# Clustered attention and two MLPs: the q rows of the cluster mask of two heads written by ScalarE, and the second MLP's coefficients prepared four heads later

**Profiler page.** How to read it: one execution, slowest core, us unless ns; L and a number is a source line. 1 busy time by engine, 2 the same in 40 slices (tenths; PEclk the granted TensorE clock), 3 DMA queues, 4 the chain that set the end, 5 groups by cost and what they waited for, 6 DMA issues and landing times.

```text
span 772.3 us, 11285 instructions
## 1 busy us (share of the span) xinstructions
PE 764.5 (99%) x3750; PEld 659.7 (85%) x3750; DVE 535.4 (69%) x800; ACT 465.2 (60%) x722; POOL 294.4 (38%) x330
## 2 busy tenths in 40 slices
PE   8999999999999999999999999999999999999998
PEld 5898999999999888888888888888888888888886
DVE  6788878878875544353343534379988798879886
ACT  4776777878887110121111332388988888888886
POOL 7886988988883798000000355420000000000000
PEclk9999999999999999999999999999999999999999
DMA  8645374473422333000000243310000100010001
GB/s 246 182 118 152 106 201 128 120 198 107 109 81 76 92 94 109 1 0 0 0 0 0 69 123 95 96 29 1 0 2 1 54 0 0 0 54 1 1 0 55
DMA packets 30312, 52.16 MB, mean 68 GB/s; under 512 B 9182, under 2 KB 11323, under 8 KB 30267
## 3 DMA queue, kind: packets, MB, share of 16 engines
q1 hardware_dynamic: 30266, 51.59, 23.6%
HBM read 29.40 MB, written 3.19 MB: 42 GB/s over the span
## 4 chain that ended last, share of the span: by engine, by line
PE 96%; DVE 3%; issue 1%; ACT 0%; DVEq 0%
PE ps L218 34%; PE ps L1298 17%; PE ps L1284 17%; PE ps L787 5%; PE ps L864 4%; PE ps L872 4%; PE ps L865 4%; PE ps L820 4%; PE ps L833 4%; PE ps L745 2%; DVE row_max L1135 1%; PE ps L885 1%; DVE eq L1124 1%; PE ps L765 0%; DVE probs_lo L416 0%
## 5 line engine op out<-in xcount | busy, mean ns | idle before, releaser
L224 ACT ACTIVATE g_hi<-g_f_corr 128x512 fp32r<-128x512 f32 x95 | 60.1, 632 | 206.4 <-PE ps L1284 189.1
L228 DVE TENSOR_TENSOR g_lo<-g_f_corr,g_hi 128x512 fp32r<-128x512 f32 x95 | 68.5, 721 | 78.5 <-ACT g_hi L224 78.5
L1003 ACT ACTIVATE probs_hi<-ps 128x768 fp32r<-128x768 f32 x96 | 78.0, 813 | 50.5 <-PE ps L833 49.8
L1135 DVE TENSOR_REDUCE row_max<-ps 128x1 fp32r<-128x768 f32 x96 | 90.8, 948 | 22.4 <-PE ps L787 22.0
L218 PE MATMUL ps<-x_hi,w_hi_b 128*128 (+1 forms) x264 | 102.7, 389 | 0.0
L218 PE MATMUL ps<-x_lo,w_hi_b 128*128 (+1 forms) x264 | 102.7, 389 | 0.0
L218 PE MATMUL ps<-x_hi,w_lo_b 128*128 (+1 forms) x264 | 102.7, 389 | 0.0
L1531 POOL TENSOR_TENSOR w_lo_b<-stage,w_hi_b 128x512 fp32r<-128x512 f32 x44 | 57.8, 1321 | 45.5 <-ACT w_hi_b L1417 43.7
L236 DVE TENSOR_SCALAR g_f_corr<-ps,alpha_c 128x512 f32<-128x512 f32 x48 | 36.0, 750 | 52.7 <-PE ps L218 52.6
L416 DVE TENSOR_TENSOR probs_lo<-ps,probs_hi 128x768 fp32r<-128x768 f32 x64 | 60.6, 947 | 12.2 <-ACT ps L1006 11.9
L416 POOL TENSOR_TENSOR probs_lo<-probs,probs_hi 128x768 fp32r<-128x768 f32 x32 | 58.8, 1836 | 20.3 <-ACT probs L1006 20.3
(11 more groups left out here) (155 smaller groups left out, 1937.0 us busy)
## 6 DMA issues: line engine op xcount, KB each, us to landing
stage<-in_moe_w_in SPq DMA_DIRECT2D x27, 256.0 KB, 2.6
stage<-in_moe_w_out SPq DMA_DIRECT2D x27, 256.0 KB, 2.7
raw<-in_qk SPq DMA_DIRECT2D x16, 384.0 KB, 3.6
op_a<-head_hi SPq DMA_DIRECT2D x32, 192.0 KB, 3.1
v_raw<-in_v SPq DMA_DIRECT2D x16, 192.0 KB, 2.4
op_b<-head_hi SPq DMA_DIRECT2D x16, 192.0 KB, 2.9
op_b<-head_lo SPq DMA_DIRECT2D x16, 192.0 KB, 3.1
scratch<-spread SPq DMA_DIRECT2D x16, 192.0 KB, 3.6
```

What stands on the lines that cost most here:

```text
L224: act.activation(g_hi[:, j % 2], g_f[:, j % 2], ACT.Copy).then_inc(g_hi_made, 1)
L228: dve.tensor_tensor(g_lo[:, j % 2], g_f[:, j % 2], g_hi[:, j % 2].bitcast(F32), ALU.subtract)\
L1003: act.activation(probs_hi[:, g % P_RING], scores(g), ACT.Exp, scale=SCALE).then_inc(exp_hi_made, 1)
L1135: dve.tensor_reduce(row_max[:, t:t + 1], guard_at(m, t), AX.XY, ALU.max).then_inc(guard_taken, 1)
```

**Old kernel.**

| | before |
|---|---|
| median of 3 runs | 773.89 us (773.85 to 774.31) |
| the profiled execution | 774.15 us, its span 772.3 us |
| TensorE matmul busy | 764.5 us, 99% of the span |
| VectorE, ScalarE, GpSimd busy | 535.4, 465.2, 294.4 us |
| from the first `sim` product of one head to the next (51.07, 67.53, 84.15, 98.41, 112.67 us) | 16.46, 16.62, 14.26, 14.26 us |
| TensorE matmul busy in these stretches | 15.82, 15.82, 14.26, 14.26 us |
| VectorE q rows of a mask, L1150 and L1151 | 549 and 556 ns, 12 times each |
| ScalarE k rows of a mask, L1027 and L1028 | 481 and 483 ns, 12 times each |
| VectorE coefficients, L1231 and L1233 | 0.15 and 0.16 us, at 65.92 and 66.10 us |

**Computes.**

```python
q_assign = argmax(q_n @ c_n.T); k_assign = argmax(k_n @ c_n.T)
scores = where(q_assign == k_assign, scale * q @ k.T, -1e9)
attn = exp(scores - max(scores)); attn = attn / sum(attn)
x = attn @ v
x = moe_ref(x)                    # x@w_in, leaky relu with alpha, @w_out
h = x @ w_in2                     # second MLP
g = (a0 + a1*h + a2*h**2 + a3*h**3) / (1 + abs(b0)*abs(h) + abs(b1)*h**2)
out = g @ w_out2
```

**Change tried.** For m = 4 and 5, ScalarE writes the q rows right behind the k rows, still behind the exponentials of unit s = 0 and ahead of those of s = 1. VectorE keeps the q rows of m = 6 and later. The two operations on the coefficients go from n = 2, s = 5 to n = 6, s = 5.

```diff
@@ scalar engine
+                def put_mask_q(m):
+                    act.activation(mask_rows(m, Q_SIDE)[:, 0:HS], masks(m, 0, 0), ACT.Copy, scale=-BIG)
+                    act.activation(mask_rows(m, Q_SIDE)[:, HS:S], masks(m, 1, 0), ACT.Copy, scale=-BIG).then_inc(mask_q_put, 1)
...
                     exp(g)
                     if n >= 2 and s == 0 and n + 2 < N:
                         put_mask_k(n + 2)
+                        if n + 2 <= HALVED:
+                            put_mask_q(n + 2)
@@ vector engine
-                    if s == 0 and n + 2 < N:
+                    if s == 0 and HALVED < n + 2 < N:
                         put_mask_q(n + 2)
...
-                    if n == 2 and s == 5:
+                    if n == HALVED + 1 and s == 5:
                         dve.wait_ge(const_loaded, 48)
                         dve.tensor_scalar(neg_coef[:], coef[:], -1.0, None, ALU.mult).then_inc(coef_step, 1)
                         dve.wait_ge(coef_step, 1)
                         dve.tensor_tensor(abs_b[:], coef[:, 4:6], neg_coef[:, 4:6], ALU.max).then_inc(coef_step, 1)
```

**After the run.** About level: a run takes 0.13% more time than it did.

The changed kernel takes 775.04 us (median of 22 runs, 774.48 to 777.55) against 774.08 us of the kernel before (22 runs beside them, 773.83 to 774.62). The ratio is 1.0013, 95% interval 1.0007 to 1.0018: it is slower by about 1.0 us, within the 0.2% that the prediction calls no change, and above the top of its range (774.6). The profiled execution of the changed kernel took 774.48 us with a span of 772.7 us; it is the fastest of the 22, so its trace shows less than the typical loss.

A forecast was written before the change was run, and what follows sets the result against it. The prediction took TensorE to bound the kernel, with VectorE holding it up a little where the change acts. Its terms summed to 0 removed and 0 added, giving 773.8 us, range 772.7 to 774.6 us.

The forecast's parts named there:

- taking the mask writes from VectorE gains nothing: Fifth and sixth heads: two 0.55 us writes leave VectorE per stretch, but it then idles 2.0 us instead of 0.9 awaiting TensorE.
- ScalarE has room for them: Masks' heads: about 0.97 us more before unit 1's exponentials, covered by 2.13 and 1.91 us idle before those of unit 2.
- the coefficients are free in the seventh head: Coefficient operations of 0.15 and 0.16 us would fall before a VectorE wait of 1.33 us in the seventh head.
- the longer rank multiply: VectorE's 0.24 us multiply at 58.51 us might stretch like the 1.65 at 76.32, adding up to 1.4; chance of slower 0.07.
- The strongest way to slower: Fifth head: stretched VectorE rank multiply adds up to 1.4 us, near 775.6 us with a late exponential; chance of slower 0.07.
- the time lost in these heads is mostly row maxima: At 57 to 65 and 72 to 79 us, the missing 4.6 us are mostly row maxima that TensorE's guards wait for.
- 0 removed and 0 added on the path to the end: Whole kernel: moving masks and coefficients neither shortens nor lengthens the path to the end, 0 us each way.

**Why the prediction was wrong in its last step and right about the masks.**

**The main cause.** The changed kernel is 1.0 us slower (775.04 us against 774.08) because ScalarE's program is four operations longer, and not because of where the masks are written. Its instructions come by DMA in blocks, here packets of 8192 bytes. The last block was fetched at 773.3 us, after the program's end; four operations more move that to 768.7 us, into the store of the last output tiles. The packet takes 0.62 us, one DMA engine's share of the store finishes late, and its landing takes 2.5 us instead of 2.0 (2.7 us in a typical run, with the masks alone moved). The end of the program follows it: the spans end 0.7 to 0.8 us behind the store's last packet in all six traces. Four tiny copies added to the kernel before, with no part of the change, gave 774.90 us beside 774.27; twelve tiny copies added to the changed kernel took the packet to 760.3 us and gave 774.25 us. Moving the masks alone gave 775.13 us, moving the coefficients alone 774.08 us. With the twelve copies the whole change is still in the kernel, so nothing else of it costs time that these medians show. That the packet shares one engine with the store is argued from the row of packets that run on alone at the end; the records do not name the engine. How much a packet delays the store stays open as well: with the four copies alone it took 0.31 us, and the stretch from the last product to the end still grew from 3.6 to 4.4 us.

The Trainium skill, in "Runtime: NRT & Kernel Launch", section "Instruction fetch mechanics", says that each engine's sequencer drives a DMA queue of its own to fetch the next block of instructions while it executes the current one, and calls the cost of crossing a block mostly hidden. The traces agree that blocks are fetched by DMA while the program runs. That each engine has a queue of its own cannot be seen in them: the profile lists packets under two instruction queues, q8 (16384 bytes) and q14 (8192 bytes), and the packets that moved with ScalarE's program and those that moved with VectorE's are both in q14. The second agrees for the other blocks, whose crossing shows in no median here, and not for the last: when it met the last store, the measured times rose by 0.6 to 1.0 us.

**Right: taking the mask writes from VectorE gains nothing.** The prediction said that the writes of 1.1 us in each of the two heads stand ahead of idle time that ends with a product of TensorE, so that VectorE would idle 2.0 us in place of 0.9. It idled 2.07 and 2.41 us (the second also without the coefficients, 0.15 and 0.16 us, which had stood ahead of it), and the two stretches took 16.49 and 16.66 us after 16.46 and 16.62.

**Right: ScalarE has room for them.** It was to pay about 0.97 us in each head out of 2.13 and 1.91 us of idle time. What is left is 1.12 and 1.23 us, and TensorE's last product starts at 768.58 us where it was 768.68.

**Right: the coefficients are free in the seventh head.** They took 0.16 us each in front of a wait for TensorE that went from 1.33 to 1.27 us; moved alone they gave a ratio of 0.9997 (0.9988 to 1.0006).

**Not the cause: the longer rank multiply.** The strongest way to slower was to be a second stretching of VectorE's rank multiply. It did not come: in the fifth head it took 0.24 us before and 0.23 after, in the sixth 1.65 and 1.63. (That the time lost in these heads is mostly row maxima was read too simply: of some 10.8 us that the chain of waits of the kernel before spends on VectorE at 57 to 65 and 72 to 79 us, row maxima are 5.3 and the long rank multiply 1.7. No term of the sum hangs on it.)

**Wrong: "0 removed and 0 added on the path to the end".** The sum looked at the engines' work in the heads that the change touches and took the rest of the program as fixed. It left out that four more operations on an engine change when its instructions are fetched for the remaining 700 us, and that the last 3.6 us of the path are a store on the same DMA engines. The missing term measured 0.5 us in the changed kernel's trace, which is its fastest run, and 0.8 us with the masks alone (4.4 us from the last product to the end, 3.6 before). The medians differ by 1.0 us. What lies between the two is not in a trace in full: ahead of the last product the changed kernel's trace loses 0.15 us. The range of 772.7 to 774.6 us was thus too narrow above.

**What to carry to other kernels.**

A change that only adds or removes a few operations on one engine, far from the critical path, can still move the end of the program, here by 0.6 to 1.0 us, as it shifts the later blocks of that engine's instructions. So when a measured difference is some 0.1% and the engines' rows agree, compare the last product and the final store first, and look for a packet of the instruction queue inside the store. Before such a difference is put down to an idea, try the same kernel with a few empty operations more: here four made the old kernel slow and twelve made the new one fast.

**What the runs showed of the hardware that was not expected.**

The instruction packets tell which engine's program grew. With four tiny operations on ScalarE alone, the 8192-byte packets near 299.6, 560.7 and 773.3 us went to 294.7, 559.0 and 769.7 us, while those near 313.3 and 727.9 us stayed at 313.7 and 728.1. With the masks alone moved from VectorE to ScalarE, the latter went to 318.9 and 733.4 us: fewer operations on VectorE put these blocks between 5 and 6 us later, more on ScalarE put its blocks 2 to 5 us earlier.

In the changed kernel a row maximum in the seventh head begins 0.18 us late, at 121.16 us, ended by nothing that the profile shows. It was there again in the changed kernel with twelve copies more (0.19 us) and in neither of the two kernels that make half of the change. In the changed kernel the two packets of ScalarE and VectorE in this part of the program start at 121.8 and 122.0 us, where they were at 124.3 and 113.2 us before. They are hardly its cause: they start 0.6 us behind it, and with the masks alone moved they are at 122.2 and 122.5 us and that row maximum is not late. The cause stays open. It cost TensorE's products about 0.1 us there and shows in no median.
